# The last six attention steps spread over two units of products, and the splits of x reordered

### Which function is being tuned?

```python
def _attn_ref(q, k, v, g_norm):                     # q, k, v: (4, 8, 576, 64)
    kv = np.einsum('bhsd,bhse->bhde', k, v)
    out = np.einsum('bhsd,bhde->bhse', q, kv)
    rms = np.sqrt(np.mean(out * out, axis=-1, keepdims=True) + 1e-06)
    return (out / rms * g_norm).astype(np.float32)

def _moe_ref(x, w_a, w_b, w_out):                   # x: (2304, 512), w: (512, 1536), w_out: (1536, 512)
    return ((x @ w_a) * (x @ w_b) @ w_out).astype(np.float32)

def _moe2_ref(x, w_gate, w_val, w_out):
    gate = 1.0 / (1.0 + np.exp(-(x @ w_gate)))
    return (gate * (x @ w_val) @ w_out).astype(np.float32)

def reference(...):
    x = attn_out.transpose(0, 2, 1, 3).reshape(B * S, H * D)
    x = _moe_ref(x, ...)
    return _moe2_ref(x, ...)
```

### What does the change do?

The tables of the first 18 steps change: the weight sums and splits come two steps later and more spread out, the blocks of `x` are split in the order 0, 3, 5, 1, 2, 4, 6 (the blocks that are no sums as soon as their steps are written) and all seven before step 18; `x_count` gives the count that a product waits for. The copies of the last batch's key-value block move ahead of the squares of steps 16 and 17 on ScalarE. The last six steps are placed by `QUERY_AT`, `ATTEND_AT` and `X_AT`, keyed by 7 times the unit plus the product: one attention behind every second product of units 0 and 1, its score banks 5 and 6 instead of 2, 5 and 6. `open_bank` is now called within product 0 ahead of its last pass, with one wait left. Waits that these orders make needless are gone.

```diff
-    W_SUMS_AT = {7: (0, 1), 8: (2, 3)}
-    W_HI_AT, W_LO_AT = {7: (0,), 8: (1,), 9: (2,), 10: (3,)}, {7: (0,), 9: (1,), 10: (2,), 11: (3,)}
-    T_SUMS_AT = {11: (0,), 12: (1,), 14: (2,), 17: (3,)}
-    X_HI_AT = {8: (0,), 11: (1,), 12: (2,), 13: (3,), 14: (4,), 16: (5,)}
-    X_LO_AT = {9: (0,), 12: (1,), 13: (2,), 15: (3,), 16: (4,), 17: (5,)}
+    W_SUMS_AT = {9: (0, 1), 10: (2, 3)}
+    W_HI_AT, W_LO_AT = {9: (0,), 11: (1,), 12: (2,), 14: (3,)}, {10: (0,), 12: (1,), 14: (2,), 16: (3,)}
+    X_FIRST = (0, 3, 5, 1, 2, 4, 6)
+    T_SUMS_AT = {11: (0,), 12: (1,), 13: (2,), 14: (3,)}
+    X_HI_AT = {8: (0,), 9: (3,), 11: (5,), 12: (1,), 13: (2,), 14: (4,), 15: (6,)}
+    X_LO_AT = {9: (0,), 10: (3,), 12: (5,), 13: (1,), 14: (2,), 15: (4,), 16: (6,)}
+    QUERY_AT = {0: 18, 2: 19, 4: 20, 6: 21, 8: 22, 10: 23}
+    ATTEND_AT = {1: 18, 3: 19, 5: 20, 7: 21, 9: 22, 11: 23}
+    X_AT = {0: 15, 1: 16, 3: 17, 6: 18, 8: 19, 10: 20, 12: 21, 14: 22, 16: 23}
     WARM_UP = 4
...
         def att_place(s):
-            return (2, 5, 6)[s % 3]
+            return (2, 5, 6)[s % 3] if s < LATE else (5, 6)[s % 2]
         def xT_place(s):
-            return 4 if s in (ALL_STEPS - 3, ALL_STEPS - 1) else 7
+            return 7
...
+        def x_count(tau, i):
+            return 7 * tau + (i if tau else X_FIRST.index(i)) + 1
...
                     pe.wait_ge(normed_ready, before + 1)
-                if s == LATE:
-                    pe.wait_ge(c21_a_ready, 1)
                 for a in range(GROUP):
...
                 pe.wait_ge(normed_ready, s + 1)
-                if xT_place(s) == qT_place(s):
-                    pe.wait_ge(qT_ready, ALL_STEPS)
                 before = before_in_bank(xT_place, s)
...
-                if v == 0 and i in (1, 3, 5):
-                    transpose_x(LATE - LAG + i // 2)
-                if v == 0 and i == 6:
-                    transpose_q(LATE)
-                if v == 1:
-                    if i < STEPS:
-                        attend(LATE + i)
-                    if i + 1 < STEPS:
-                        transpose_q(LATE + i + 1)
-                    if i >= LAG:
-                        transpose_x(LATE + i - LAG)
-                if v == 2 and i < 2:
-                    transpose_x(LATE + 4 + i)
+                k = 7 * v + i
+                if k in QUERY_AT:
+                    transpose_q(QUERY_AT[k])
+                if k in ATTEND_AT:
+                    attend(ATTEND_AT[k])
+                if k in X_AT:
+                    transpose_x(X_AT[k])
...
                 if v == 0:
-                    pe.wait_ge(x_lo_ready, 7 * tau + i + 1)
+                    pe.wait_ge(x_lo_ready, x_count(tau, i))
                 if i == 0:
...
-                    if u == 2:
-                        pe.wait_ge(normed_ready, LATE + 4)
                     if u >= 2:
...
                     for n_pass, (w, xx) in enumerate(((w_hi, x_hi), (w_hi, x_lo), (w_lo, x_hi))):
+                        if u == 0 and i == 0 and c == 1 and n_pass == 2:
+                            open_bank()
                         last = pe.matmul(to[:, 0:HT], w[:, u % 2, at, c, :], xx[:, i, c, :],
...
-                pe.wait_ge(x_lo_ready, 1)
-                pe.wait_ge(w_lo_ready, 1)
                 pe.wait_ge(normed_ready, LATE - 2)
...
                     transpose_q(s + 2)
-            open_bank()
...
                 act.wait_ge(xT_done, s + 1)
+                if s == 0:
+                    act.wait_ge(g_loaded, 32)
                 b, r, group = place_of(s)
...
             def late(v, i):
-                if v == 0 and i == 0:
-                    split_x(0, 6)
-                if v == 0 and i in (1, 3, 5):
-                    write_x(LATE - LAG + i // 2)
-                if v == 0 and i == 6:
-                    copy_q(LATE)
-                if v == 1:
-                    if i < STEPS:
-                        square(LATE + i)
-                    if i + 1 < STEPS:
-                        copy_q(LATE + i + 1)
-                    if i >= LAG:
-                        write_x(LATE + i - LAG)
-                    if i < STEPS:
-                        root(LATE + i)
-                if v == 2 and i < 2:
-                    write_x(LATE + 4 + i)
+                k = 7 * v + i
+                if k - 1 in ATTEND_AT:
+                    root(ATTEND_AT[k - 1])
+                if k in QUERY_AT:
+                    copy_q(QUERY_AT[k])
+                if k in ATTEND_AT:
+                    square(ATTEND_AT[k])
+                if k in X_AT:
+                    write_x(X_AT[k])
...
             copy_q(1)
-            act.wait_ge(g_loaded, 32)
             for s in range(LATE):
                 b, i = divmod(s, STEPS)
+                if b == BATCHES - 2 and i in (STEPS - 2, STEPS - 1):
+                    copy_kv(b + 1, i - STEPS + 2)
                 square(s)
...
                     copy_kv(0, 1)
-                if i == STEPS - 2:
+                if i == STEPS - 2 and b < BATCHES - 2:
                     copy_kv(b + 1, 0)
-                if i == STEPS - 1:
+                if i == STEPS - 1 and b < BATCHES - 2:
                     copy_kv(b + 1, 1)
...
                     normalise(LATE - 1)
-                    split_x(0, 6)
-                if v == 1:
-                    if i:
-                        invert(LATE + i - 1)
-                    if i < STEPS:
-                        sum_squares(LATE + i)
-                    if i:
-                        normalise(LATE + i - 1)
+                k = 7 * v + i
+                if k - 1 in ATTEND_AT:
+                    invert(ATTEND_AT[k - 1])
+                if k - 2 in ATTEND_AT:
+                    normalise(ATTEND_AT[k - 2])
+                if k in ATTEND_AT:
+                    sum_squares(ATTEND_AT[k])
...
             def split_x(tau, i):
-                dve.wait_ge(x_hi_ready, 7 * tau + i + 1)
+                dve.wait_ge(x_hi_ready, x_count(tau, i))
                 dve.tensor_tensor(x_lo[:, i, :, :], x_source(tau, i), x_hi[:, i, :, :].bitcast(F32),
```

### What does the profiler show before the change?

How to read it: one execution, slowest core, us unless ns; L and a number is a source line. 1 busy time by engine, 2 the same in 40 slices (tenths; PEclk the granted TensorE clock), 3 DMA queues, 4 the chain that set the end, 5 groups by cost and what they waited for, 6 DMA issues and landing times.

```text
span 895.4 us, 15793 instructions
## 1 busy us (share of the span) xinstructions
PE 879.8 (98%) x5565; PEld 861.1 (96%) x5565; DVE 650.5 (73%) x1264; ACT 517.2 (58%) x1051; POOL 17.3 (2%) x81
## 2 busy tenths in 40 slices
PE   8999999999999999999999999999999999999997
PEld 7988999999999999999999999988999999999997
DVE  1687998973787894677995788983787894676773
ACT  3777745563655584555574656663666574656452
POOL 1121000000000000000000000000000000000000
PEclk9999999999999999999999999999999999999999
DMA  9983388787467583436583768789457585446275
GB/s 252 264 226 106 101 305 289 283 279 250 134 202 260 185 295 102 142 141 212 178 275 104 244 235 284 282 303 306 144 198 266 174 290 176 143 141 221 79 243 165
DMA packets 101805, 189.77 MB, mean 212 GB/s; under 512 B 6752, under 2 KB 56928, under 8 KB 101728
## 3 DMA queue, kind: packets, MB, share of 16 engines
q1 hardware_dynamic: 101728, 188.77, 64.1%
HBM read 146.28 MB, written 42.47 MB: 211 GB/s over the span
## 4 chain that ended last, share of the span: by engine, by line
PE 91%; DVE 3%; ACT 2%; issue 2%; DMA 1%; POOL 0%; SPq 0%; ACTq 0%; POOLq 0%; DVEq 0%
PE bank L827 57%; PE bank L912 10%; PE bank L910 10%; PE bank L865 6%; PE bank L868 5%; PE bank L738 2%; PE bank L754 1%; DMA wo<-wo_dram 1%; DMA kv_in<-in_v_dram 1%; PE bank L725 1%; DVE sum_sq L1247 1%; PE bank L768 0%; ACT squares L981 0%; DVE t_raw L1360 0%; ACT w_hi L1027 0%
## 5 line engine op out<-in xcount | busy, mean ns | idle before, releaser
L827 PE MATMUL bank<-x_hi,w_hi 128*128 128x384 f32 x1008 | 340.0, 337 | 2.0 <-ACT kv L975 1.7
L827 PE MATMUL bank<-x_hi,w_lo 128*128 128x384 f32 x1008 | 338.4, 336 | 0.0
L827 PE MATMUL bank<-x_lo,w_hi 128*128 128x384 f32 x1008 | 338.0, 335 | 0.0
L827 PEld LDWEIGHTS bank<-x_hi,w_hi 128*128 128x128 f32 x1008 | 189.6, 188 | 6.2 <-issue 2.9
L827 PEld LDWEIGHTS bank<-x_lo,w_hi 128*128 128x128 f32 x1008 | 189.8, 188 | 2.3
L827 PEld LDWEIGHTS bank<-x_hi,w_lo 128*128 128x128 f32 x1008 | 189.6, 188 | 0.0
L1073 ACT ACTIVATE h_parts<-h 128x384 fp32r<-128x384 f32 x184 | 95.7, 523 | 81.2 <-PE bank L912 25.1
L1330 DVE TENSOR_TENSOR w_lo<-s_raw,w_hi 128x512 fp32r<-128x512 f32 x144 | 98.9, 687 | 47.3 <-ACT w_hi L1027 46.8
L1330 DVE TENSOR_TENSOR w_lo<-w_raw,w_hi 128x512 fp32r<-128x512 f32 (+1 forms) x144 | 79.7, 553 | 72.7 <-ACT w_hi L1027 72.7
L1371 DVE TENSOR_TENSOR h_parts<-h,h_parts 128x384 fp32r<-128x384 f32 x184 | 100.1, 553 | 22.2 <-ACT h_parts L1073 21.9
L1162 ACT ACTIVATE bank<-bank 128x384 f32<-128x384 f32 x72 | 34.2, 475 | 104.0 <-PE bank L827 104.0
(11 more groups left out here) (93 smaller groups left out, 864.1 us busy)
## 6 DMA issues: line engine op xcount, KB each, us to landing
wo<-wo_dram SPq DMA_DIRECT2D x60, 512.0 KB, 4.8
s_raw<-s_dram SPq DMA_DIRECT2D x48, 512.0 KB, 4.6
wo<-wo_sums_dram SPq DMA_DIRECT2D x48, 512.0 KB, 4.4
s_dram<-s_raw SPq DMA_DIRECT2D x24, 512.0 KB, 4.7
wo_dram<-wo SPq DMA_DIRECT2D x24, 512.0 KB, 5.1
wo_sums_dram<-h_parts SPq DMA_DIRECT2D x12, 1024.0 KB, 7.1
w_raw<-in_moe_w_a_dram SPq DMA_DIRECT2D x18, 512.0 KB, 3.8
w_raw<-in_moe_w_b_dram SPq DMA_DIRECT2D x18, 512.0 KB, 3.5
```

The source lines that it names most:

```text
L827: last = pe.matmul(to[:, 0:HT], w[:, u % 2, at, c, :], xx[:, i, c, :], start=(OPENS[i] and c == 0 and n_pass == 0), stop=(c == 1 and n_pas ...
```

### How fast was the old version?

| | before |
| --- | --- |
| time, median of 3 runs | 897.13 us |
| profiled execution, its own time | 896.99 us |
| span in its profile | 895.4 us |
| TensorE busy | 879.8 us (98%) |
| VectorE busy | 650.5 us (73%) |
| ScalarE busy | 517.2 us (58%) |
| share of TensorE in the chain that ended last | 91% |
| products of the units (L827) in that chain | 57% |

### Did it help?

Change in run time: -0.22%.

The kernel after takes 894.73 us (median of 20 runs, 893.24 to 897.17), the kernel before 896.63 us beside it (median of 20, 895.62 to 900.45). The ratio is 0.9978 with a 95% interval of 0.9971 to 0.9986, 1.9 us less. In a later group on one chip the same kernel took 894.62 us against 897.48 us, ratio 0.9965 (0.9954 to 0.9977).

What follows compares the result with a forecast made beforehand. TensorE and VectorE pace steps 13 to 16 side by side; afterwards TensorE waits or crawls. Early waits net of the loop's price -1.3, late steps -1.3, stalls +0.6: -2.0 us, giving 895.2 us, range 892.6 to 897.6.

Steps and rivals of the forecast that it cites:

- two likelier outcomes: Whole kernel: faster by over 0.2% with chance 0.52, or within 0.2% with chance 0.36.
- the price in the loop: Steps 9 to 14: VectorE's added sums and splits bring the loop's last attention about 3 us later, 67 instead of 64.
- the two early waits: After step 17: waits for normalised step 15 (1.01 us) and key-value copy (1.67 us) vanish; 4.3 us lost there.
- the clock: After step 17: mean granted clock of 0.78 should stay up with no pause; counted within the 4.3 us lost.
- late steps: Last six steps: spreading hides most of 1.3 us lost at their end; two banks and root order cost about 0.6 us.

### Why was the prediction right?

The change makes the kernel 1.9 us faster (894.73 against 896.63 us, ratio 0.9978, interval 0.9971 to 0.9986), and 2.9 us in a second group (894.62 against 897.48 us); forecast were 895.2 us and 2.0 us less. Whether the gain is over 0.2%, the line that the forecast drew between its two likelier outcomes, the first group leaves open (0.14 to 0.29%) and the second affirms (0.23 to 0.46%).

The main cause is that TensorE no longer stands and then crawls between the last step of the attention loop and the third unit of products. From the attention of step 17 to the fourth product of unit 2 the kernel before took 36.1 us, with waits of 1.01, 1.67, 0.58 and 0.29 us and a granted clock down to 0.50; the kernel after took 31.9 us, with waits of 0.81, 0.23 and 0.21 us at a clock of 1.00. Of these 4.2 us the loop took 2.0 back. Below, the stage is the stretch from the attention of step 7 to that product, 66.32 us before and 64.15 us after.

So the mechanism is the forecast one, but its sum came out right partly by luck: three terms were off and cancel. The price in the loop was put at 3 us and is 2.0. The gain from the two early waits and the clock was put at 4.3 us and is 3.0: with the spreading alone left out the stage is 65.24 us, 1.1 us shorter than before, in spite of a loop 1.9 us longer. The late steps were put at 0.7 us net (1.3 gained, 0.6 paid) and give 1.1 to 1.2.

The step on the price in the loop: forecast was that more sums and splits in steps 9 to 14 fill VectorE's queue and bring the attention of step 17 about 3 us later. It came 2.0 us later, and with the new tables alone it came 2.0 us later too, at no gain in time (896.94 us, ratio 0.9999). About 1.1 us of it is paid already at steps 12 and 13, where ScalarE copies the queries late because it waited 1.22 us for a sum behind VectorE's weight work, and 0.8 us at step 17, which waits for the normalised step 14 as forecast. With only the weight sums and splits put back to steps 7 to 11 it came 1.4 us sooner and the time fell to 892.88 us. The mechanism is shown, its size was put 1 us too high. The added work was 2.4 us (VectorE busy for 26.54 against 24.15 us) and not 3, and idle time takes up part of it: with the weights early VectorE worked as long, 26.64 us, and step 17 came only 0.6 us later than before.

The step on the two early waits: forecast was that moving the copy and the bank opening takes both away, and that 4.3 us stand behind them. That is the weak step. With these two moves alone the kernel took 896.13 us, 1.3 us less than before, and TensorE waited 2.5 us at other places of the same unit, mostly for ScalarE to write x. The 1.3 us are the clock: eight useless multiplies in the longer wait, with nothing moved, gave 896.29 us and a stage of 65.58 us against 65.59 us for the moves. Nor did the moves shorten the stage where the attention steps were spread (64.40 us with the spreading alone, 64.46 us with these moves as well). Removing a wait did not remove the lateness behind it. Only with the blocks of x ready do the moves pay: with the new tables alone the stage is 66.49 us, with tables and moves 65.24 us, both at a clock of 1.00. In the change this gain is hidden by the late weight work: with the spreading and the moves in place, the new order of x took the stage from 64.46 to 62.37 us when the weights stayed early, and to 64.15 us with the weights as in the change. These are lengths from one execution each, and differences of 0.1 us in them say nothing.

The step on the clock: forecast was that with no pause it stays up. Shown by useless work: eight multiplies put into the 1.67 us pause of the kernel before brought it from 897.48 to 896.29 us and the mean clock to 0.998 or more in 11 of 12 runs, where before had that in 5 of 29. The pause filled, TensorE came from the first multiply of product 1 to the third of product 2 in 1.86 us instead of 3.35. The prediction took this slow clock, about 1.5 us of its 4.3, as paid in every run, and 55 of 71 runs of before show a mean of 0.997 or less; they took 897.69 us in the median against 896.54 us for the other 16. It is worth 1.2 us rather than 1.5, because other waits take some of it back. After the change 2 of 32 runs show 0.997 or less. The Trainium skill, page "TensorE: Matmul & The Clock Gate", section "What's actually happening", says that the slower clock is the default and that activity releases it; the traces agree (0.50 from 70 to 72 us in the kernel before, behind the pause, and 1.00 with the pause filled).

The step on the late steps: 1.3 us regained at their end and 0.6 us paid for two banks and the new order of root and query copy. The waits at the end (0.58 and 0.29 us) are gone, and the spread steps wait 0.21 us for copied queries. Leaving the spreading out of the change cost 1.4 us (896.01 against 894.62 us) and 1.1 to 1.2 us of stage; alone it gave 1.6 us. The gain is there and in the whole change the price was put too high.

Queues explain what ordering can do here. In a variant where the copies of the first key-value half stood behind the root of step 15 they waited for VectorE's sum with it: the root, the copies, the split and the squares behind them started in the program's order (64.25, 64.46, 65.25 and 66.00 us), and nothing was gained (893.53 us against 892.88). The same page of the Trainium skill, section "Architectural detail: the array is 16× 32×32, not 1× 128×128", calls the queues of ScalarE and VectorE strict first-in first-out; these rows agree.

What stays open: with both the copies and the last split out of the way of the squares (892.67 us) product 0 started 1 us sooner and the stage was no shorter, 62.48 against 62.37 us. That the normalisation of step 15 and the chain behind it gate it is argued from the multiply that comes late, and no run has shortened that chain alone.

### What carries over to other kernels?

Before a wait is priced by its length, ask what TensorE would wait for next: here two waits of 2.7 us in all were removed and 2.5 us of other waits took their place. What shortened the path was independent work dealt out between the products, and the operands of the next products made ready before them. Put preparations (sums, splits) into the steps in which the preparing engine is idle and not into those where its queue already sets the pace: the same work on VectorE moved by some steps changed the time by 1.7 us. Pauses of 1 to 2 us on TensorE can cost as much again in clock (2.7 us of pauses and 1.5 us of slow clock here); filling one with multiplies that nobody reads is a cheap test of that, and tells the gain of the clock from that of the work moved.

### What did the runs show of the hardware?

Eight needless multiplies made a kernel 1.2 us faster. They filled a pause of 1.67 us, and the granted clock stayed at its upper level (2.4 GHz), where in the profile of before, with a pause of 1.01 us and 1.5 us of work ahead of this one, it stood at 0.50 (1.2 GHz) from 70 to 72 us. It depends on the execution: 16 of 71 executions of before show no such loss in their mean clock, and with the tables alone a pause of 1.4 us, with two of 0.8 us ahead of it, left the clock at 1.00 in the profile.

At the start the column of the granted clock and the rows disagree: 1.00 from 12 to 20 us in the kernel after, with 24 multiplies in 2.82 us that take 1.61 us later. How long this lasts differs between executions of one kernel (step 7's attention at 36.27 and at 32.79 us), and it is larger than the effect measured here, so profiles should be aligned behind it. What causes it no run here shows.
